# Experts' stage: two low parts made with their own step instead of behind the next maximum

### What is the reference?

```python
logits = x @ w_gate                      # two of four experts for each row
for e in range(4):
    q, k, v = x @ wq[e], x @ wk[e], x @ wv[e]
    scores = scale * (q @ k.transpose(0, 2, 1))
    scores = np.where(causal, -1000000000.0, scores)
    scores = scores - scores.max(-1, keepdims=True)
    a = np.exp(scores)
    a /= a.sum(-1, keepdims=True) + 1e-09
    ye = a @ v @ wo[e]
    # out += gate weight of e * ye
```

### Which lines change?

Two more uses leave VectorE's waiting list and are done right behind their own step's maximum: ("pv", 0, 0), the first half of the first two experts' products with the values, at step (2, 2), and ("qk", 0, 1), the second half of the next batch's first queries and keys, at step (3, 3). The order of the other engines' lists is the same.

```diff
-    AT_ONCE = ("down",)
+    AT_ONCE = (("down",), ("pv", 0, 0), ("qk", 0, 1))
...
                         uses = [(of_batch(s, u), u)
                                 for u in step_uses(e, i, s == 0, s == batches - 1)]
-                        waiting = [bu for bu in uses if late and bu[1][0] not in AT_ONCE]
+                        waiting = [bu for bu in uses if late and bu[1] not in AT_ONCE]
                         for b, use in uses:
                             if (b, use) not in waiting:
                                 do(b, use)
```

### Where does the old version spend its time?

How to read it: one execution, slowest core, us unless ns; L and a number is a source line. 1 busy time by engine, 2 the same in 40 slices (tenths; PEclk the granted TensorE clock), 3 DMA queues, 4 the chain that set the end, 5 groups by cost and what they waited for, 6 DMA issues and landing times. The chain is left out here.

```text
span 1176.6 us, 19898 instructions
## 1 busy us (share of the span) xinstructions
PE 1120.3 (95%) x7088; PEld 928.5 (79%) x7088; DVE 810.7 (69%) x1573; ACT 620.0 (53%) x1228; POOL 686.5 (58%) x689
## 2 busy tenths in 40 slices
PE   6999999999999999997899989779999999999998
PEld 5877778777777777786778777568888888888897
DVE  5788888888888888857556565655548754686554
ACT  4666666666666566546565656633334333443331
POOL 5888989989899899734333425422344333633330
PEclk9999999999999999999999999999999999999999
DMA  8211122222222121001001012132122512223121
GB/s 208 62 59 51 47 59 62 61 61 62 62 61 62 32 61 41 22 6 32 2 1 42 1 36 75 43 118 86 53 72 68 171 55 67 72 77 105 56 68 54
DMA packets 76593, 71.47 MB, mean 61 GB/s; under 512 B 11856, under 2 KB 54864, under 8 KB 76496
## 3 DMA queue, kind: packets, MB, share of 16 engines
q1 hardware_dynamic: 75888, 69.90, 19.9%
q10 hardware_dynamic: 608, 0.30, 0.1%
HBM read 60.74 MB, written 9.44 MB: 60 GB/s over the span
## 5 line engine op out<-in xcount | busy, mean ns | idle before, releaser
L645 DVE TENSOR_REDUCE part_max<-psA 128x1 f32<-128x384 f32 x465 | 250.4, 556 | 58.3 <-PE psA L380 35.5
L574 ACT ACTIVATE pT<-psA 128x576 f32<-128x576 f32 x288 | 187.6, 652 | 159.1 <-PE psA L399 150.4
L271 POOL TENSOR_TENSOR pT<-pT 128x576 f32<-128x576 f32 x157 | 222.6, 1418 | 25.7 <-ACT pT L574 3.6
L2156 DVE TENSOR_TENSOR hidden_parts<-psC,hidden_parts 128x384 f32<-128x384 f32 x168 | 91.0, 554 | 129.2 <-PE psC L2004 119.6
L380 PE MATMUL psA<-kT,qT 128*128 128x384 f32 x465 | 165.6, 378 | 5.2 <-DVE part_max L645 4.7
L413 PE MATMUL psA<-pT,v_raw 128*64 128x288 f32 x1152 | 153.8, 412 | 0.0
L1829 POOL TENSOR_TENSOR w_raw<-w_raw 128x256 f32<-128x256 f32 x24 | 17.7, 736 | 215.0 <-DMA w_raw<-in_moe_w_ch 214.8
L390 PE MATMUL psA<-qT,kT 128*128 128x288 f32 x576 | 132.4, 311 | 0.0
L399 PE MATMUL psA<-qTm,kT 128*128 128x288 f32 x576 | 123.2, 295 | 0.5 <-ACT qTm L560 0.5
L413 PEld LDWEIGHTS psA<-pT,v_raw 128*64 128x64 f32 x1152 | 76.9, 136 | 53.2 <-issue 6.3
L390 PEld LDWEIGHTS psA<-qT,kT 128*128 128x128 f32 x576 | 98.5, 189 | 18.4 <-issue 14.0
(11 more groups left out here) (197 smaller groups left out, 2632.4 us busy)
## 6 DMA issues: line engine op xcount, KB each, us to landing
w_raw<-in_moe_w_ch SPq DMA_DIRECT2D x48, 256.0 KB, 3.1
k_raw<-in_k SPq DMA_DIRECT2D x32, 288.0 KB, 3.1
v_raw<-in_v SPq DMA_DIRECT2D x32, 288.0 KB, 2.8
q_raw<-in_q SPq DMA_DIRECT2D x31, 256.0 KB, 3.3
w_even<-in_moe_w_ch SPq DMA_DIRECT2D x12, 512.0 KB, 5.0
w_odd<-in_moe_w_ch SPq DMA_DIRECT2D x12, 512.0 KB, 4.9
u_rows<-x_all SPq DMA_DIRECT2D x16, 256.0 KB, 2.0
u_even<-u_rows SPq DMA_DIRECT2D x2, 1536.0 KB, 6.8
```

The costliest lines, as they stand in the source:

```text
L271: nc.gpsimd.tensor_tensor(pT[:, KT, :], pT[:, KT, :], pT[:, j, :], ALU.add).then_inc(part_summed, 1)
L574: nc.scalar.activation(pT[:, j, :].rearrange("p (a c) -> p a c", a=2), scores[n % 2][:, :, 0:HALF], ACT.Exp, scale=0.5 * float(D) ** -0.5) ...
L645: nc.vector.tensor_reduce(part_max[u][:, t, c:c + 1], maxes[n % 2][:, 0:PIECE], AX.X, ALU.max).then_inc(max_freed[n % 2], 1)
L2156: nc.vector.tensor_tensor(to, session((k, n))[:, 0:W], other, ALU.add).then_inc(added, 1)
```

### How long did it take before?

| | |
|---|---|
| median of three runs | 1180.08 us (1177.22 to 1180.35) |
| profiled execution | 1178.35 us |
| its span | 1176.6 us |
| TensorE busy | 1120.3 us, 95% |
| VectorE busy | 810.7 us, 69% |
| ScalarE busy | 620.0 us, 53% |
| GpSimd busy | 686.5 us, 58% |
| granted clock, mean | 0.992 |

### What was predicted before the run?

TensorE was taken as nearly always busy in the experts' stage, so only its waits count. Gains of 3.0 + 1.8 + 0.6 + 0.5 = 5.9 us, less 0.9, leave 5 us: 1175.0 us, range 1171.5 to 1178.5.

### Faster or slower?

| | before | with the change |
|---|---|---|
| median time | 1180.37 us | 1175.55 us |
| span of the profiled execution | 1176.6 us | 1173.7 us |
| TensorE busy | 1120.3 us | 1121.2 us |
| VectorE busy | 810.7 us | 812.2 us |

A forecast was written before the change was run, and what follows sets the result against it.

The forecast's parts named there:

- The first batch's end: At the first batch's end, low keys made early remove 2.0 us of idle and some 1.3 us of slowed clock; counted 3.0 us.
- The later ends: At the next two batch ends only the 0.91 us of moved low parts leaves VectorE's queue: 0.9 us each, 1.8 us.
- The values: The 1.40 us transpose waits go, but x's low part still holds a bank: 0.4, 0.1, 0.1, last batch 0.5 us.
- The deduction: 0.9 us taken off the 5.9 us sum for waits on probabilities and copies that grow behind it, leaving 5 us.
- The way to slower: VectorE, waiting for high parts, delays each maximum by 0.5 us, with another clock fall: about 1184 us; slower by over 0.3%: 0.04.

### Why was the prediction right, and which terms were off?

The whole change took the time from 1180.37 to 1175.55 us, ratio 0.9957 (0.9949 to 0.9965). The forecast was 1175.0 us, faster.

**Main cause.** VectorE works its list in order, and it made two low parts (the small parts of split operands: of the first experts' products with the values, and of the next batch's first queries and keys) only behind the next maximum, while TensorE needed the PSUM banks that they free, or the keys themselves, before that. Made with their own step they end, or shorten, three sets of waits. Each set was run alone, against runs of the kernel before beside it: the low values alone gave a ratio of 0.9990 (0.9978 to 1.0002), the next batch's low keys at the first batch's end alone 0.9985 (0.9974 to 0.9995), the low keys at the two later ends alone 0.9989 (0.9979 to 1.0000). Their product, 0.9964, is within the whole change's interval. Taken alone, the values' set is not clear of no change, and the later ends' only just; in the traces, where stretches between the same instructions of TensorE are compared, the sets win 2.02, 2.69 and 2.02 us. No set carries the change by itself, and the first batch's end is the largest.

**The first batch's end: predicted 3.0 us, right in mechanism.** The step said that TensorE's 2.00 us of idle there, which were put down to the late low keys, and a fall of the granted clock to 0.53 behind it would both go. In the trace they did: the idle was gone, the clock stayed at 1.00 and the stretch from the batch's last product of the values and gates (64 rows) to the 20 products of probabilities and values early in the next batch fell from 14.05 to 11.36 us, 2.69 us. That the clock is half of this in the trace was shown by filling the idle with eight useless products and leaving the keys late: the clock held and the stretch fell by 1.34 us. The three profiled executions with that idle open (the kernel before, the values moved alone, the keys at the later ends alone) had the fall right behind it, at 0.51 to 0.58 over 3.3 us. The five without it did not have it there. The page "TensorE: Matmul & The Clock Gate" of the Trainium skill, section "What's actually happening", says that a gate on the array's clock passes all or half of the pulses by how busy the array has been lately. The traces agree: the granted clock is 1.00 or 0.50, in windows that hold both something between, and a busy TensorE keeps it up.

**What of it reached the time: less.** With the keys alone the trace holds 4.70 us of shorter stretches, but the time fell by 2.2 us (0.8 to 3.7). For the first end alone it was 2.7 us against 1.8 us (0.6 to 3.1). The granted clock shows where much of this went. The 3.3 us at 0.53 take an estimated 0.0013 off the mean clock of an execution (3.3 times 0.47, over 1176.6). If no other fall had come in their place, the mean would have risen by that. It did not: it is 0.9928 over the 52 executions of the kernel before that ran beside the experiments, 0.9927 over the 19 of the change and 0.9923 over the 12 with the keys alone, each known to about 0.0004. In the other experiments it lies between 0.9919 (the keys at the later ends alone) and 0.9935 (the idle filled; half of the rise), and 0.9940 over the four with the low part of x moved too. So what the clock gives at the first end was on average lost at other places. Without those 1.34 us the traces hold 5.39 us for the whole change and 3.36 us for the keys alone, and both are within the intervals of the times. This rests on mean clocks that are each rounded to 0.001, not on traces of these executions.

The traces show such falls. In two of the five profiled executions without the early fall, the clock fell a little later, behind a wait of 1.19 or 1.20 us for the copied probabilities. There it cost about 1.6 us (48.45 us for a stretch of 46.83). With the keys at the later ends alone it fell behind a wait of 1.41 us for the low values, at a cost of 1.70 us. The clock also falls elsewhere in this program (three to six low stretches in a profiled execution, its last microseconds apart), and one profile for each kernel can't tell how often it does at each place.

**The later ends: predicted 0.9 us each, measured 1.01.** The step said that VectorE, close behind with the gates and additions, would let only the time of the two moved low parts through, though the wait was 1.48 us. The wait went, and one of 0.68 us came in its place, on an addition of results to x that VectorE makes behind the next batch's first maximum.

**The values: predicted 0.4, 0.1, 0.1 and 0.5 us, measured 0.46, 0.23, 0.25 and 1.08.** The step took a wait of 1.40 us three times, where the trace of before has 1.25, 1.40 and 1.40 us, and said that it would go but that the low part of x, still behind the maximum, would hold the last transposes. It did: waits of 0.94, 0.79 and 0.79 us on it appeared. The last batch has no such transposes, and there I sized the term at half: its wait fell from 1.57 to 0.47 us, and that was won in full.

**The deduction was put in the wrong place.** The forecast took 0.9 us off its sum of 5.9 for waits on probabilities and copies that would grow behind the changed places. Such waits did grow (0.94 to 1.19 us behind the first end, 0 to 0.68 us at each later end), but inside the stretches measured above; behind them all the distance to the next output product that both traces show is 25.85 us before and 25.86 us after. The sum itself was too low (5.9 against 6.73 us), and the time kept less of it than the traces show. These errors offset each other, so that 1175.0 us came so near 1175.55 us was in part luck.

**The way to slower** was that VectorE, waiting for ScalarE's high parts, delays each maximum by 0.5 us. It does wait, 0.97 us behind the high values. In the second batch the masked copy ahead of the maximum starts 1.23 us after the scores in place of 0.86. That is 0.37 us later, near the 0.5 us feared. But all seven stretches got shorter, so the delay did not reach TensorE as lost time.

### What carries over to other kernels?

Where an engine works a list in order and frees buffers, a wait named after a result tells where that result stands in the list, not what moving it will win: look up who claims the next buffers, because the next item of the same list often takes the wait over (1.40 us became 0.31 + 0.79 us here). Compare stretches between the same instructions in two traces: those of this kernel repeat to a few hundredths of a microsecond unless the clock falls inside them, where whole times scatter by some microseconds. And read the granted clock behind each idle of a busy TensorE, since a short wait can cost more than half its length again (1.34 us behind 2.00 us). But don't book what the clock gives at one place of one trace as time: compare the mean clock of many executions first (0.9928 before, 0.9927 after).

### What did the runs show of the hardware?

Eight useless products of 512 columns made a stretch of this program shorter by 1.34 us, because the idle of 2.00 us that they filled brought 3.3 us at about half clock with it. A nearby wait of 1.19 us was followed by a fall in one execution (the 20 products behind it took 3.58 us) and not in another of the same length (2.12 us). A wait of 1.41 us in the second batch was followed by a fall in one execution (20 products took 3.80 us), while in the trace of the kernel before the same wait of 1.40 us was not. Idles of 1.48 us at the later batches' ends had none behind them in any trace that has them. And taking away a fall at one place left the mean clock over many executions where it was (0.9928 and 0.9927), as other falls came in its place.
